# First MLP block: four raw slots for w_ch2, weight sums in steps 3 to 12, early ring loads, later ures and un

## The diff under test

The sums' region was padded with an unused tile; it now holds `w2_raw`, four of whose slots take the w_ch2 units 2 to 15 (by `u % 4`), with one of four semaphores each. `sums_at_step` gives each step its sums, 16 in steps 3 to 12, on ScalarE, VectorE, GpSimd and the queue. SyncE's order changes as below. The last two pieces are ScalarE's; VectorE (even sums) and GpSimd (odd ones) change likewise with `sum_lo`.

```diff
-    sums_pad = sb(sums_at, "w_unused", [P, HF, BLK])
+    w2_raw = sb(sums_at, "w2_raw", [P, 8, CH])
...
     def raw_unit(n):
         q, u = first_units[n]
-        return stage[:, u % 2] if q is None else w1_raw(q, u)
+        return w1_raw(q, u) if q is not None else stage[:, u] if u < 2 else w2_raw[:, u % 4]
...
+    def sums_at_step(f):
+        per = (0, 0, 0, 1, 1, 2, 1, 2, 2, 1, 2, 2, 2)
+        return range(sum(per[:f]), sum(per[:f + 1])) if f < len(per) else range(0)
...
         def load_w2(f):
-            if f >= 2:
-                splits_done(sp, unit_at[(None, f - 2)] + 1)
-            else:
+            if f >= 4:
+                splits_done(sp, unit_at[(None, f - 4)] + 1)
+            elif f < 2:
                 chunks_ready(sp, DFT_READY)
-            sp.dma_start(stage[:, f % 2], w_ch2[f * P:(f + 1) * P, :]).then_inc(w2_in[f % 2], DMA)
+            sp.dma_start(raw_unit(unit_at[(None, f)]), w_ch2[f * P:(f + 1) * P, :]).then_inc(w2_in[f % 4], DMA)
...
                 if q == 0 and b == B - 2:
                     all_stored(sp, 2)
                     load_un(0)
-                    load_un(1)
...
         def mlp_first():
+            for f in range(2, 4):
+                load_w2(f)
+            load_un(1)
+            for f in range(4, 6):
+                load_w2(f)
             for u in range(4):
                 load_w1(A21, u)
-            for u in range(4):
                 load_w1(A22, u)
-            for f in (2, 3):
-                load_w2(f)
             for f in range(1, NH + 2):
                 for n in made_at(f):
                     store_unit(n)
                     q, x = first_units[n]
-                    if q is None and x + 2 < NH:
-                        load_w2(x + 2)
-                if f >= 4 and f - 4 < len(SUMS):
-                    store_sum(f - 4)
-                if f == 2:
+                    if q is None and x + 4 < NH:
+                        load_w2(x + 4)
+                for k in sums_at_step(f):
+                    store_sum(k)
+                if f == 4:
                     sp.wait_ge(turned, NJ)
                     load_un(2)
-                if f == 6:
+                if f == 8:
                     load_ures(0)
-            for k in range(NH - 2, len(SUMS)):
-                store_sum(k)
+                for n in range(FIRST_UNITS - RINGW, FIRST_UNITS):
+                    if freed_at(n) == f:
+                        load_unit(1, n - FIRST_UNITS + RINGW)
 
         def mlp(n):
-            for r in range(UNITS):
+            for r in range(RINGW if n == 1 else 0, UNITS):
                 load_unit(n, r)
                 if r == RINGW:
                     store_out(n - 1)
-                if r == RINGW + 4:
+                if r == 34:
                     load_ures(n)
-                if n == 1 and r in (10, 12) or n > 1 and r in (30, 31):
-                    m = 2 * n + (1 if n == 1 and r == 10 or r == 30 else 2) + (0 if n == 1 else 2)
-                    if m < NG:
+                for m, at, before in ((2 * n + 1, RINGW + 1, n == 1), (2 * n + 2, 16, n == 1), (2 * n + 3, 29, True), (2 * n + 4, 31, True)):
+                    if r == at and before and m < NG:
                         sp.wait_ge(turned, NJ * (m - 1))
                         load_un(m)
-                if n == 1 and r in (30, 31):
-                    m = 2 * n + 3 + r - 30
-                    sp.wait_ge(turned, NJ * (m - 1))
-                    load_un(m)
...
             # ScalarE, mlp_first; VectorE (even k) and GpSimd (odd k) likewise with sum_lo
-                if f >= 3:
-                    sum_hi(f - 3)
+                for k in sums_at_step(f):
+                    sum_hi(k)
...
             turn_copy(1, range(NJ))
-            for k in range(NH - 3, len(SUMS)):
-                sum_hi(k)
```

More of the change, by code:

```diff
@@ L257, in build @@
     w1_in = [sem(f"w1_in{i}") for i in range(4)]
-    w2_in = [sem(f"w2_in{i}") for i in range(2)]
+    w2_in = [sem(f"w2_in{i}") for i in range(4)]
     w_hi_done, s_hi_done, w_added = sem("w_hi_done"), sem("s_hi_done"), sem("w_added")
@@ L401, in unit_hi @@
         if q is None:
-            nc.scalar.wait_ge(w2_in[u % 2], DMA * (u // 2 + 1))
+            nc.scalar.wait_ge(w2_in[u % 4], DMA * (u // 4 + 1))
         else:
@@ L1895, in mlp_first @@
                         unit_lo(n)
-                if f >= 3 and (f - 3) % 2 == 0:
-                    sum_lo(f - 3)
+                for k in sums_at_step(f):
+                    if k % 2 == 0:
+                        sum_lo(k)
                 for m, at in ((1, (2, 3, 4, 6, 7)), (2, (8, 9, 10, 11, 12))):
@@ L1905, in mlp_first @@
             turn_lo(1, range(NJ))
-            for k in range(NH - 3, len(SUMS)):
-                if k % 2 == 0:
-                    sum_lo(k)
         def mlp(n):
@@ L2105, in mlp_first @@
                         add_form(k)
-                if f >= 3 and f - 3 < len(SUMS) and (f - 3) % 2:
-                    sum_lo(f - 3)
-            sum_lo(len(SUMS) - 1)
+                for k in sums_at_step(f):
+                    if k % 2:
+                        sum_lo(k)
         def mlp(n):
```

## The computation

```python
x = attention(q, k, v)                         # softmax of q over features, of k over tokens; q_s @ (k_s^T v)
xk = mu_k * x + (1 - mu_k) * x_prev;  xr = mu_r * x + (1 - mu_r) * x_prev
x = sigmoid(xr @ w_r) * (relu(xk @ w_k) ** 2 @ w_v)
# _moe2_ref, x is (8, 576, 512), w_ch1 (512, 2048), w_ch2 (2048, 512)
X = np.fft.fft(x, axis=1)
X = np.fft.fft(X, axis=2)
u = x + np.real(X)
un = (u - mean(u, -1)) / np.sqrt(var(u, -1) + 1e-06)
ch = np.maximum(un @ w_ch1, 0.0) @ w_ch2
return u + ch
```

## Where the time went without the edit

| | |
|---|---|
| three runs | 1612.84, 1617.29, 1618.71 us (median 1617.29) |
| profiled execution | 1611.2 us, span 1609.2 us, mean granted clock 0.986 |
| PE busy | 1538.9 us (96%) |
| DVE, ACT, POOL busy | 898.5, 600.5, 484.2 us |
| chain that ended last | PE 83%, DVE 6%, DMA 3%, issue 3%, POOL 2%, ACT 2% |
| DMA | 235.22 MB, mean 146 GB/s |

### Its profile

One profiled execution on the slowest core, in us unless ns is written; L12 is line 12 of the kernel. 1 busy time (PEld: TensorE's weight loads), 2 busy tenths in 40 slices (PEclk: granted clock), 3 DMA queues, 4 the chain that ended last, 5 costly groups with the idle time before them and its releaser, 6 DMA issues.

```text
span 1609.2 us, 25976 instructions
## 1 busy us (share of the span) xinstructions
PE 1538.9 (96%) x9552; PEld 1384.7 (86%) x9552; DVE 898.5 (56%) x1589; ACT 600.5 (37%) x1108; POOL 484.2 (30%) x293
## 2 busy tenths in 40 slices
PE   4799999999999999999899879999999999999999
PEld 4799999999999999999877668888888888888887
DVE  6656464646464644588756528523962297236523
ACT  4555455555545454344433322322222222213121
POOL 3535151515242526577427322100310022001200
PEclk9999999999999999999999979999999999999999
DMA  8440404141423113477557785525753474338522
GB/s 191 118 119 31 119 32 115 41 106 52 94 62 88 37 48 100 175 248 233 197 171 299 279 301 185 179 94 187 244 189 99 146 272 146 104 102 297 177 93 78
DMA packets 197594, 235.22 MB, mean 146 GB/s; under 512 B 122565, under 2 KB 144262, under 8 KB 195462
## 3 DMA queue, kind: packets, MB, share of 16 engines
q1 hardware_dynamic: 196454, 234.09, 46.0%
q10 hardware_dynamic: 1056, 0.00, 0.0%
HBM read 173.23 MB, written 60.82 MB: 145 GB/s over the span
## 4 chain that ended last, share of the span: by engine, by line
PE 83%; DVE 6%; DMA 3%; issue 3%; POOL 2%; ACT 2%; SPq 1%; DVEq 0%; ACTq 0%; POOLq 0%
PE bank L328 26%; PE bank L330 25%; PE bank L329 25%; DMA u_scratch<-ub 3%; PE bank L897 2%; PE bank L924 1%; POOL xk_lo L2006 1%; POOL xr_lo L2001 1%; PE bank L1046 1%; PE bank L910 1%; DVE kmix L1522 1%; PE bank L1056 1%; DVE qmax L1574 1%; DVE kmix L1520 1%; ACT xr_hi L1260 0%
## 5 line engine op out<-in xcount | busy, mean ns | idle before, releaser
L328 PE MATMUL bank<-ring,h_split 128*128 128x512 f32 x576 | 226.1, 393 | 4.2 <-issue 4.2
L330 PE MATMUL bank<-ring,h_split 128*128 128x512 f32 x576 | 225.4, 391 | 0.0
L329 PE MATMUL bank<-ring,h_split 128*128 128x512 f32 x576 | 225.2, 391 | 0.0
L328 PE MATMUL bank<-uf,ring 128*128 128x512 f32 x512 | 204.1, 399 | 18.2 <-DMA ring<-w_scratch 8.1
L330 PE MATMUL bank<-uf,ring 128*128 128x512 f32 x512 | 201.4, 393 | 0.0
L329 PE MATMUL bank<-uf,ring 128*128 128x512 f32 x512 | 201.3, 393 | 0.0
L328 PE MATMUL bank<-sq_hi,wv_hi 128*128 128x288 f32 x512 | 161.2, 315 | 6.0 <-DVE sq_lo L1700 5.8
L328 PE MATMUL bank<-xk_hi,wk_hi 128*128 128x288 f32 x512 | 158.7, 310 | 8.3 <-DVE sq_lo L1700 6.6
L2124 POOL TENSOR_TENSOR unT<-unT 128x1024 f32<-128x1024 f32 x16 | 39.5, 2479 | 406.6 <-DVE uf L1915 315.8
L1705 DVE SCALAR_TENSOR_TENSOR bank<-bank,relu 128x288 f32<-128x288 f32 x128 | 59.1, 461 | 169.0 <-ACT relu L1293 168.8
L329 PE MATMUL bank<-xk_lo,wk_hi 128*128 128x288 f32 x512 | 152.3, 298 | 0.0
(11 more groups left out here) (200 smaller groups left out, 3622.5 us busy)
## 6 DMA issues: line engine op xcount, KB each, us to landing
ring<-w_scratch SPq DMA_DIRECT2D x176, 512.0 KB, 3.4
w_scratch<-ring SPq DMA_DIRECT2D x28, 512.0 KB, 4.8
kn<-in_k SPq DMA_DIRECT2D x64, 144.0 KB, 3.2
vn<-in_v SPq DMA_DIRECT2D x64, 144.0 KB, 3.6
x_scratch<-x2o SPq DMA_DIRECT2D x64, 144.0 KB, 2.0
x2f_scratch<-x2f SPq DMA_DIRECT2D x32, 288.0 KB, 2.6
x2fT<-x2f_scratch SPq DMA_DIRECT2D x8, 1152.0 KB, 7.0
u_scratch<-ub SPq DMA_DIRECT2D x48, 192.0 KB, 4.5
```

The source lines that it names most:

```text
L328: nc.tensor.matmul(out_, l_hi, r_hi, start=first, stop=False)
L329: nc.tensor.matmul(out_, l_hi, r_lo, start=False, stop=False)
L330: return nc.tensor.matmul(out_, l_lo, r_hi, start=False, stop=last)
```

## Forecast, written ahead of the run

The prediction took TensorE to bound the kernel where the change acts, stopping only for weights not yet in the ring. Its terms, 8.1 + 8.0 + 4.9 + 2 - 3, gave about 20 us, so 1597 us; range 1584 to 1609.

## Timing with the edit

The kernel now needs 1.5% less time.

The changed kernel took 1589.98 us (median of four runs, 1588.01 to 1596.63) against 1615.07 us for the kernel before (four runs, 1611.49 to 1618.71): a ratio of 0.9852, 95% interval 0.9813 to 0.989. The profiled execution took 1588.01 us, its span 1586.1 us, at a mean granted clock of 0.994.

What follows compares the result with a forecast made beforehand.

Steps and rivals of the forecast that it cites:

- The first stop: TensorE's 8.1 us wait at 920 to 930 for the second block's first ring loads, queued behind sum stores; expected to go.
- The second stop: TensorE's 8.0 us wait at 950 to 960, read as ures and un sharing engines with needed units; expected to go.
- The low clock: Low granted clock behind both waits in the second block: about 4.9 us of lost work, counted as gain.
- three windows of 10 us: Basis of the 4.9 us behind both waits: 3.71 us at clock 0.57, 2.80 at 0.78, 9.22 at 0.71.
- The middle one: The 2.80 us at granted clock 0.78, counted as low clock behind the waits.
- Four slots for w_ch2 and the first block: Of 4.2 us of waits near 840 to 860, 2 us gained; GpSimd's additions stay.
- The forecast's own step: In the first block, four slots for w_ch2 free the loads from the splits; counted within the 2 us gain.
- The denser sums: Sums, unit stores and w_ch2 share steps 5 to 12 at an estimated 380 GB/s; 3 us taken off.
- The first half: Denser sums saturate the transfers, and ScalarE waits for a free sum slot ahead of its relu.
- the forecast way to lose everything: Strongest way to not faster: denser sums stall TensorE, all given back, 1617 us; within 0.5% 0.11, slower 0.05.
- The second half: TensorE stalls a few microseconds in most steps, which gives all back, 1617 us.
- its +2 and -3: 2 us gained from waits near 840 to 860; 3 us lost to shared transfers in steps 5 to 12.

## Afterwards

### Why the forecast of 1597 us was right, and where its steps failed

The main cause of the gain is that two stops of TensorE at and in the second MLP block went away, 8.05 us and 7.99 us, with the low clock behind them. From the second block's first matmul to the end the kernel took 1609.2 - 926.29 = 682.9 us before and 1586.1 - 916.69 = 669.4 us after. That is 13.5 us, and 8.05 us ahead of it: 21.5 of the 23.1 us by which the span shrank. The figure is steady: in all five traces in which neither stop occurs this stretch took 669.4 to 669.6 us. The rest nearly cancels, as below; 1.8 us lie ahead of the last Fourier batch (its first products began at 791.88 before and at 790.04 after). Of these, 1.7 were there by 758 us, ahead of the first instruction that the change moves (the second group's un, issued at about 786 before), so they are no gain of the change.

*The first stop: right in cause, too broad in what cures it.* The forecast said that the last sum stores held the first ring loads back in the in-order queue, and that early sums together with early loads would end the wait. With the sums at their old pace and only the loads put ahead of the last sum stores, the kernel took 1588.65 us with no such wait; with the loads behind them, 1598.62 us with a wait of 8.1. The two kernels differ in nothing else, so the place in the queue is the whole cause. The early sums were not needed for it. The other way round, with early sums, the first block's list holds nothing behind step 13 except these loads, so that by the listing their new place changes no order; that was argued, not run.

*The second stop: right that it goes, wrong why.* The forecast took this stop for a weight that was late: ures and un took the transfers that TensorE's units needed, and a full ring and a later ures would help. The trace before shows the ring loads landed in 3.1 to 4.5 us, and VectorE standing 10.35 us at the statistics that read un, with the next form and the bank reads that TensorE waits for behind them in its program order; TensorE went on 0.1 us after that form was made. With ures and un of the second block put back at their old places and the ring as far ahead the kernel took 1600.76 us and TensorE stood 8.22 us; with ures alone put back, 1591.39 us and no stop. So what helped is that the fourth group's un (1 MB, the tokens that VectorE normalises next) is issued behind ring load 7 and ahead of ures, which is earlier than before (behind load 10), not later: its statistics ran at 934.39 without a wait for it. With un ahead, moving ures brought nothing: from the second block's first matmul on it took 669.5 us with ures at its old place and 669.4 with it moved. Whether moving ures alone, with un left late, would have shortened the stop was not run. That the term came out to size is partly luck: the edit also moved un forward, and the forecast gave this no part in it. The profile had named this releaser "issue"; the name was found in VectorE's own waits, which the forecast had not read. The Trainium skill, "TensorE: Matmul & The Clock Gate", section "Architectural detail", says that VectorE's queue is a strict FIFO; the trace agrees: sums of banks that TensorE had filled by 952.8 ran only at 958.28, behind the statistics that waited for un.

*The low clock: 4.9 us forecast, 5.5 measured* (13.5 - 7.99). The forecast added 1.6, 0.6 and 2.7 us from three windows of 10 us. The middle one was misread: its 2.80 us of work lie ahead of the second stop and ran at full clock. The window from 930 to 940, at 0.91 (0.9 us), was left out. The two slips nearly cancel. Both windows in the kernel before (length, busy time by engine, granted clock, DMA share, GB/s):

```profile
930.00:940.00 10.00, 10.00 (x48) 8.13 (x47) 1.22 (x1) 5.25 (x9) 0.00 (x0) 0.91 0.86 291
...
950.00:952.79 2.79, 2.79 (x13) 1.99 (x11) 0.00 (x0) 0.00 (x0) 0.00 (x0) 1.00 1.01 368
```

With one stop put back at a time, 1.6 us (the first) and 2.4 us (the second) came on top of the wait itself, 4.0 together.

*Four slots for w_ch2 and the first block: 2 us gained by forecast, 2.9 us lost.* The block, without the stop at its end, went from 97.3 to 100.2 us. The forecast's own step came true: the slots freed the splits from the loads of w_ch2. ScalarE's waits for these in the block before,

```profile
ACT ring L408 <- DMA stage<-in_moe_w_ch: 14.9, 3, 7.7
```

are gone. But what GpSimd did next came no sooner, because the second group's un had moved into the block. It left the Fourier stage, where VectorE's wait for a store of u fell from 5.21 to 2.63 us and TensorE came to the first block sooner (29.1 us from the last batch's first products to it before, 26.4 after). But in the block GpSimd can add only when the last raw units of w_ch1 are in, and they now queue behind this un and four loads of w_ch2. GpSimd after the change, then before it:

```profile
837.54 5.44 POOL L454 TENSOR_TENSOR w_sum<-w_far 128x512 f32<-128x512 f32 x4 [10.64 <-DMA w_far<-in_moe_w_ch]
842.95 1.71 POOL L417 TENSOR_TENSOR ring<-w_raw,ring 128x512 fp32r<-128x512 f32 x1
```

```profile
837.47 5.95 POOL L450 TENSOR_TENSOR w_sum<-w_far 128x512 f32<-128x512 f32 x4
843.38 1.72 POOL L413 TENSOR_TENSOR ring<-stage,ring 128x512 fp32r<-128x512 f32 x1
```

The additions began at the same moment, though the block had begun 4.5 us sooner, and the split of a ring unit behind them released TensorE at 844.75 after a wait of 4.64 us (before: at 845.20, after 1.98). What was won ahead of the block was given back in it. With this un back in the Fourier stage the block took 97.3 us again and the median was 1590.85 us, no different (its traced execution took 1597.58 us, with 36.3 us from the last batch's first products to the block, so the balance rests on the medians); with the additions two to a step in place of four the block took 95.0 us. The moved un is not the only cause of the longer block: the denser sums, next, cost about as much. The slots' own share was not run alone.

*The denser sums: 3 us forecast as a cost, about 2 seen in the block.* In the changed kernel the transfers were full from 860 to 905 us (17.33 MB, mean 385 GB/s, against 14.21 MB and 316 before), and a unit's store landed in 7.5 us (median) in place of 4.4. The first half of the forecast way to lose everything did come: ScalarE waited for free sum slots, which it never did before.

```profile
ACT w_split L430 <- DMA w_scratch<-w_split: 10.9, 7, 2.6
```

The second half did not: TensorE's one wait from 860 to 905 us was 0.8 us, for an h_split whose relu had stood right behind one of these waits (1.52 us, relu at 875.95). The cost shows in the length of the first block. In three traces with the dense sums and the moved un (the changed kernel, and the two with ures, or ures and un of the second block, put back) it was 100.2, 99.3 and 100.3 us; in two with the sums at their old pace 98.2 and 97.2: about 2 us. The medians do not resolve it: with the sums at their old pace the kernel took 1588.65 us, a ratio of 0.9855 against 0.9852, with intervals that overlap.

*The sum.* The forecast's 8.1 + 8.0 + 4.9 + 2 - 3 = 20 us stand against 23.1 us in the two profiled spans: 8.05 + 7.99 + 5.5 for the stops and the clock, 2.7 won ahead of the first block less 2.9 lost in it, and 1.8 us ahead of that, nearly all ahead of what the change touches. So the two stops and their clock were sized right, the second for a reason that the forecast did not have, and its +2 and -3 came to about nothing together. The medians moved by 25.1 us.

### What to carry to other kernels

In one in-order queue, what decides is what stands in front of the load that the next stage needs first: put it ahead of stores that nobody waits for yet, and such stores can keep their pace. When a wait has no named releaser, read the waits of every engine that feeds the one that stands: a small load that an in-order engine reads early can stop the matmuls though no weight is late. And an earlier arrival at a stage is worth only as much as what that stage itself waits for moves with it.

### What the runs showed of the hardware

After each stop, of 8.05 and 7.99 us, TensorE ran at half clock for a while: in the kernel before, the two stretches of 5 us from the first matmul behind each stop (length, busy time by engine, granted clock, DMA share, GB/s):

```profile
926.29:931.29 5.00, 5.00 (x12) 3.98 (x13) 0.00 (x0) 0.59 (x1) 0.00 (x0) 0.50 1.02 416
...
960.78:965.78 5.00, 5.00 (x12) 3.94 (x13) 4.97 (x10) 0.13 (x1) 4.73 (x2) 0.50 0.44 165
```

0.50 is the lower of the two levels, 1.2 GHz. In the run with the ring loads behind the sum stores the same stretch after an equal stop (8.14 us) held 18 matmuls at 0.69: the price of a stop of one length was not the same from run to run.

The transfers, reads and writes together, held 419 GB/s in the changed kernel from 900 to 910 us at a busy share of 1.03. The Trainium skill, "DMA: Bandwidth & Descriptors", section "Specifications", gives 435 GB/s as the ceiling of the SBUF side; the trace agrees, 419 lies below it. The same section's limit of about 358 GB/s for one core's memory (there half of what two cores share) did not hold for this one core: its mean from 860 to 905 us was 385, and the measurement decides.
